# Rounded copies of expert weights: made on GpSimd instead of loaded a second time

**Trace summary.** The page is one execution under the profiler, slowest core; times in us unless marked ns, Lnnn a source line. Parts: engine busy times, 40 slices in busy tenths (PEclk is TensorE's granted clock), DMA queues, the critical chain, the costliest instruction groups (busy, mean ns, idle before and its releaser), DMA issues. The chain is left out here.

```text
span 920.6 us, 16418 instructions
## 1 busy us (share of the span) xinstructions
PE 845.7 (92%) x4941; PEld 746.3 (81%) x4942; DVE 403.3 (44%) x773; ACT 281.9 (31%) x592; POOL 268.4 (29%) x274
## 2 busy tenths in 40 slices
PE   0999999954999999998996799999999999999997
PEld 0898888853889888897986588888888888888886
DVE  8488888884222323223234655333323323322322
ACT  2534444431233222322232343222222222222221
POOL 8234345533655576652000503003003003000000
PEclk9999999985999999999999799999999999999999
DMA  6445579518798878869210201001001001000000
GB/s 250 129 130 151 154 230 268 158 61 280 219 289 223 227 228 243 253 166 288 88 51 28 68 0 35 30 1 35 28 0 35 28 0 34 28 0 0 29 1 29
DMA packets 55170, 103.48 MB, mean 112 GB/s; under 512 B 5920, under 2 KB 41120, under 8 KB 54368
## 3 DMA queue, kind: packets, MB, share of 16 engines
q0 software_dynamic: 20080, 57.55, 21.5%
q1 hardware_dynamic: 30960, 38.01, 12.9%
q10 hardware_dynamic: 4096, 7.51, 2.7%
HBM read 86.53 MB, written 16.32 MB: 112 GB/s over the span
## 5 line engine op out<-in xcount | busy, mean ns | idle before, releaser
L1455 PE MATMUL p_g<-wt 128*128 (+1 forms) x576 | 144.8, 393 | 2.3 <-issue 2.3
L1455 PE MATMUL p_v<-wt 128*128 (+1 forms) x576 | 143.7, 392 | 0.0
L1417 DVE TENSOR_TENSOR gh<-p_v,sg 128x512 f32<-128x512 f32 x72 | 49.7, 691 | 208.1 <-PE p_v L1455 199.9
L1455 PEld LDWEIGHTS p_v<-wt 128*128 128x128 f32 x576 | 108.8, 189 | 23.1 <-DVE gh L1417 0.4
L1455 PEld LDWEIGHTS p_g<-wt 128*128 128x128 f32 x576 | 105.5, 188 | 21.5 <-issue 2.7
L127 POOL TENSOR_TENSOR wt<-raw,wt 128x2048 f32 (+2 forms) x21 | 88.6, 4229 | 62.2 <-DMA wt<-in_w 45.2
L1177 PE MATMUL ep_h<-wt,exh 128*128 x310 | 96.8, 410 | 4.9 <-POOL wt L127 3.1
L1467 PE MATMUL p_o<-wt,ghh 128*128 128x320 f32 x288 | 90.4, 314 | 0.5 <-DVE ghl L1419 0.5
L1363 ACT CAST ghh<-gh 128x512 fp32r<-128x512 f32 x72 | 44.6, 619 | 146.9 <-DVE gh L1417 146.9
L1311 POOL DMA_INDIRECT yg<-ys_sorted,keep_pos x24 | 23.9, 995 | 224.8 <-PE gp_x L1444 217.9
L1113 DVE TENSOR_TENSOR ehl<-ep_th,ehh 128x512 fp32r<-128x512 f32 x62 | 40.0, 686 | 112.7 <-ACT ehh L1089 112.7
(11 more groups left out here) (226 smaller groups left out, 1454.1 us busy)
## 6 DMA issues: line engine op xcount, KB each, us to landing
wt<-in_w POOLq DMA_DIRECT2D x8, 1280.0 KB, 9.9
raw<-in_w POOLq DMA_DIRECT2D x7, 1280.0 KB, 15.0
wt<-in_w POOLq DMA_DIRECT2D x8, 1024.0 KB, 5.9
raw<-in_w POOLq DMA_DIRECT2D x7, 1024.0 KB, 12.2
kv<-in_kv ACTq DMA_DIRECT2D x20, 320.0 KB, 3.3
xin<-xs_sorted SPq DMA_DIRECT2D x32, 192.0 KB, 3.8
ys_sorted<-ey SPq DMA_DIRECT2D x31, 192.0 KB, 1.9
ktk<-in_k SPq DMA_DIRECT2D x24, 180.0 KB
```

The costliest lines, as they stand in the source:

```text
L1417: nc.vector.tensor_tensor(h[f % 2][:], p_v[:], sg[f % 2][:], ALU.mult).then_inc(h_done, 1)
L1455: last = nc.tensor.matmul(bank[:], w, x.rearrange("p u t -> p (u t)"), start=(i == 0), stop=(i == len(pairs) - 1))
```

**Starting point.**

- time before, median of 3: 925.12 us
- the profiled execution's own time: 922.23 us
- its span in the trace: 920.6 us
- TensorE busy (matmuls): 845.7 us, 92%
- VectorE busy: 403.3 us, 44%
- ScalarE busy: 281.9 us, 31%
- GpSimd busy: 268.4 us, 29%
- mean granted TensorE clock, of full speed: 0.975
- DMA, whole span: 103.48 MB, 112 GB/s
- queue 0 (GpSimd's loads): 57.55 MB, 21.5% of 16 engines

**Task.**

```python
logits = x @ w_gate                       # x: 3072 x 320, 8 experts
e_idx = np.argmax(logits, axis=1)
for e in range(E):                        # w1[e]: 320 x 1024, w2[e]: 1024 x 320
    mask = e_idx == e
    h = np.maximum(x[mask] @ w1[e], 0.0)
    ye = h @ w2[e]
    out[mask] = gate_w[mask, None] * eom[mask, e, None] * ye
```

**Change tried.** For the two large weight blocks (256 rows of `w1`, all of `w2`), the loads of the high parts go away for experts 1 to 7. GpSimd makes the high part with a copy from the plain weights into the rounded type, waits for the copy, and subtracts as before. The two loads of the remaining 64 rows stay. Expert 0 is loaded as before.

```diff
@@ low_part
     dst, raw, high = ((s["lo1"], raw1, s["hi1"]), (s["lo2"], raw2, s["hi2"]), (s["rem_lo"], raw_rem, s["rem_lo"]))[n]
-    if n == 0:
-        pool.wait_ge(keep.hi_in, e * 64 + 64)
+    if n < 2:
+        nc.gpsimd.tensor_copy(high, raw).then_inc(keep.hi_made, 1)
+        pool.wait_ge(keep.hi_made, e * 2 + (n - 1))
         lone(pool)
     if n == 2:
+        pool.wait_ge(keep.hi_in, e * 32 + 64)
+        lone(pool)
         pool.wait_ge(keep.w_ready, e * 3 + 2)
         lone(pool)
     nc.gpsimd.tensor_tensor(dst, raw, high.bitcast(F32), ALU.subtract).then_inc(keep.w_ready, 1)
@@ split
-                load_high(pool, keep, w1_d, w2_d, e, at)
+                load_high(pool, keep, w1_d, w2_d, e, at, (1, 2))
@@ program
         keep.hi_in = m.sem("hi_in")
+        keep.hi_made = m.sem("hi_made")
```

**Estimate beforehand.** TensorE's matmuls were taken to bound the expert stage, with GpSimd pacing the weights. From 925.1 us, 3.0 us of weight waits and 0.6 us of activation waits were subtracted, giving about 921.5 us, range 917 to 927.

**Outcome.** The edit saved 0.52% of the run time.

The changed kernel takes 918.81 us (median of 14 runs, 916.0 to 921.1); the kernel before takes 923.92 us (14 runs, the first three among them). The ratio is 0.9948 with a 95% interval of 0.9933 to 0.9963: a gain of 0.52%, or 4.8 us (3.4 to 6.2).

What follows compares the result with a forecast made beforehand.

Steps and rivals of the forecast that it cites:

- The chain of the forecast: Expert stage: TensorE is the bound, GpSimd paces the weights at 27.5 us an expert, and little of its saving reaches the end.
- the wait for the second load: GpSimd, each expert: idle for 7.15 us until the second load has landed; the change was to take this wait away.
- the case to which it gave 0.30: Whole kernel: faster by over 0.5%, chance 0.30.
- the one to which it gave 0.58: Whole kernel: time within 0.5% of the kernel before, chance 0.58.
- 5.7 us for both: GpSimd, each expert: cost of the two added copies, scaled from 10.29 us of subtractions by 465 to 843 ns.
- The forecast of 25 us an expert: GpSimd's time for one expert's weights: 27.5 - 7.2 - 1.4 + 5.7 and perhaps 0.4 for handing over.
- 3.1 us of waits for weights: TensorE in the expert stage: three waits for GpSimd's weights, at most 1.4 us each; nearly all to go, 3.0 us.
- smaller delays: TensorE in the expert stage: perhaps 0.6 of 2.4 us of smaller activation waits saved, as the second load is gone.
- The largest small wait: TensorE in the expert stage: among 2.4 us of smaller waits for activations, of which perhaps 0.6 us would go.
- The way to slower: GpSimd's copies run at the subtractions' rate, 29.6 us an expert; TensorE waits, about 933 us; slower by over 0.5%, chance 0.12.

**Why the prediction was right.**

**The cause.** The kernel became 4.8 us (3.4 to 6.2) faster because GpSimd finishes an expert's weights in about 23.5 instead of 27 us, so that TensorE no longer waits for them. At three successive experts, three tiles apart, TensorE needs only 25.6 us from one to the next: it waited 3.1 us there in the trace of the kernel before, and not at all after the change. This is shown from both sides. When the changed kernel's GpSimd was slowed to 28.1 us an expert by making each copy twice, with its lower traffic kept and the loads of the gated layer's weights, which GpSimd issues after the last expert, held back to a fixed tile, TensorE waited 6.1 us for weights, and the kernel took 925.7 us against 918.1 us without the slowing; the kernel before, with those loads held back to the same tile, took 924.8 us. When the 16.5 MB were moved again, but to a place for which nobody waits, the pace was 25.1 us, no wait for weights came back and the gain stayed (a ratio of 0.9953, interval 0.9932 to 0.9973).

**The chain of the forecast held.** It said that TensorE is the bound, that GpSimd paces the weights, that the copies cost less than the wait for the second load that they replace, and that only TensorE's small waits reach the end. The time lay in its range (917 to 927 us), 2.7 us below its likeliest value of 921.5; 1.2 us of that is the starting point, since the kernel before took 923.92 us in 14 runs and not the 925.12 of the first three. The gain of 0.52% falls just inside the case to which it gave 0.30, faster by over 0.5%; the measured interval (0.37 to 0.67%) reaches into the one to which it gave 0.58, within 0.5%. On which side it fell is chance.

**The copies were priced too high.** The forecast scaled the subtractions by the ratio of a small copy to a small two-input operation (465 to 843 ns) and came to 5.7 us for both; they took 1.89 and 2.32 us, 4.2 us, and 0.27 us each for handing over to the subtraction. From the two sizes, 2048 and 2560 elements a partition, a copy takes 0.84 ns an element and a subtraction (4.62 and 5.74 us) 2.2 ns; what is left for each operation, whatever its size, is an estimated 0.13 to 0.17 us. That fixed part weighs more on the small copy, so the small ratio was too high for the large blocks. The forecast of 25 us an expert was therefore 1.5 us too long, which cost it nothing: at 25.1 us, with the traffic put back, TensorE did not wait either. The section "Engine selection" of the Trainium skill's GPSIMD Engine Reference says that GpSimd is about twice as slow as VectorE in two-input elementwise operations and roughly at line rate in one-input ones. The trace of the kernel before agrees on the first: the 128x2048 subtraction took VectorE 2.28 us for expert 0 and GpSimd 4.62 us, a factor of 2.0. On the second, no run here has a copy of this size on VectorE; on GpSimd itself the two costs an element differ by a factor of 2.6.

**The waits were sized a little too small.** The forecast took 3.0 us from the trace's 3.1 us of waits for weights and 0.6 us from smaller delays. Between the two traces the three tiles at those waits became shorter by 3.9 us and two tiles near the start by 1.05 us, 4.9 us together, close to the measured gain. In these traces a wait cost more than its length. And one trace is one draw: with only the gated layer's loads held back, the kernel before waited 4.5 us for weights, 3.3 us of it at one expert for which the second load was late, and that expert's first tile took 5.1 us longer, part of it at a granted clock of 0.50.

**The largest small wait stayed.** Of the waits for activations the forecast counted on 0.6 of 2.4 us from lighter traffic. The one of 2.24 us is caused by something else: the gated layer's weights, issued by GpSimd right after the last expert. It was 2.61 us after the change, 0.6 us with the pace slowed a little, and 5.46 us with the pace made faster than the change makes it.

**The way to slower was real but not taken.** The forecast gave 933 us, 8 us more than the kernel before, if the copies ran at the subtractions' rate, 29.6 us an expert. No run had that pace. At 28.1 us, with the gated layer's loads held back, the kernel took 925.7 us: 7.6 us more than the changed kernel, but only 0.9 us more than the kernel before with the same loads held. So the direction was right, and the size of 8 us was not tried.

Not settled: why two early tiles are 1.05 us shorter. In both traces of the kernel before (as it was, and with the gated layer's loads held back) they are long: the activations ahead of them landed after 11.1 and 11.5 us, and TensorE waited 0.16 and 0.54 us for them. In the changed kernel, and with the traffic put back into device memory, they are short, and the same load landed after 9.3 and 9.5 us. So the second load into the slot itself, or the moment of its issue, remains possible, and some of the 0.6 us that the forecast expected from lighter traffic may lie here; this was not tried apart.

**What to carry to other kernels.**

An engine that prepares operands can show 29% busy and still set the pace of a few steps: look for waits of the bound engine that recur at the preparing engine's period, and compare that period with the time that the bound engine needs for the steps they feed (here 27 us against 25.6). Making a second form of data that is already on the chip paid here because the copies (4.2 us) are shorter than the wait for loading it again (7.15 us) and the difference took the pace below that time; once the consumer no longer waited, a still faster pace brought nothing. When an off-path engine speeds up, look at what it issues next: fix the moment of that before comparing variants whose difference is half a per cent.

**What was not expected of the hardware.**

Six loads of 6.7 MB in all, issued by GpSimd, hold up one load of 192 KB of activations issued by SyncE: it lands after 12 to 16 us instead of 2.3, in every one of eight profiles. Two tiles in flight hide most of that, and 0.6 to 5.5 us of wait are left; where the wait was 2 us or longer with tiles still to follow, a following tile took 1.4 to 2.3 us more (9.94 instead of 8.45 us in the changed kernel). Right after the wait the granted clock was 0.50 of full speed, the lower of the two levels (1.2 GHz): from 408.8 to 412.1 us in the changed kernel, where TensorE had waited 2.61 us, and from 438.6 to 441.9 us in the kernel before, where it had waited 2.24.

The first transposes of the expert stage came either at 218.3 to 218.8 us (five profiles) or at 222.4 to 222.6 us (three), with no relation to the edit that these eight show: profiles of the kernel before and of changed ones lie among the early ones. One pair of spans is therefore no measure of a change of 5 us.
